# Bucket attention before two MLPs: parts of q and k made in place from loads to both partition halves, one-hot bucket rows in place of bit codes, marker column copied by ScalarE

**Trace summary.** The page is one execution under the profiler, slowest core; times in us unless marked ns, Lnnn a source line. Parts: engine busy times, 40 slices in busy tenths (PEclk is TensorE's granted clock), DMA queues, the critical chain, the costliest instruction groups (busy, mean ns, idle before and its releaser), DMA issues.

```text
span 760.6 us, 15584 instructions
## 1 busy us (share of the span) xinstructions
PE 696.5 (92%) x6240; PEld 616.2 (81%) x6240; DVE 425.9 (56%) x713; ACT 330.6 (43%) x586; POOL 323.9 (43%) x264
## 2 busy tenths in 40 slices
PE   7598778597979698999999999999999999999998
PEld 4376556474757477999999999999999999988886
DVE  6999687687869689444144635532433335764000
ACT  6544343434434453633536225645345354705100
POOL 5925344261709489545647400235535644240000
PEclk9689898888989798999999999999999999999999
DMA  4956675859494840100110000000110110401001
GB/s 154 222 141 156 171 167 141 215 124 228 110 226 102 210 116 24 53 32 29 43 39 28 1 1 1 28 29 28 53 31 28 34 50 0 166 1 69 28 28 41
DMA packets 34812, 63.67 MB, mean 84 GB/s; under 512 B 5872, under 2 KB 20032, under 8 KB 34752
## 3 DMA queue, kind: packets, MB, share of 16 engines
q1 hardware_dynamic: 34448, 62.78, 31.6%
q10 hardware_dynamic: 304, 0.07, 0.0%
HBM read 42.01 MB, written 3.19 MB: 59 GB/s over the span
## 4 chain that ended last, share of the span: by engine, by line
PE 64%; SPq 12%; DVE 7%; DMA 7%; POOL 5%; issue 2%; ACT 1%; ACTq 0%; POOLq 0%; DVEq 0%
PE pair_bank L1357 14%; PE pair_bank L1359 14%; PE pair_bank L1358 14%; PE bank L1357 6%; PE bank L1358 6%; PE bank L1359 6%; SPq L364 4%; DMA sq<-codes 4%; SPq L370 3%; PE pair_bank L1261 3%; PE bank L1279 3%; POOL hl L502 3%; SPq L347 2%; SPq L377 2%; POOL hl L482 2%
## 5 line engine op out<-in xcount | busy, mean ns | idle before, releaser
L712 ACT ACTIVATE prob<-pair_bank,ebias,escale 128x768 f32<-128x768 f32 x96 | 95.2, 992 | 144.8 <-DVE ebias L977 144.4
L1261 PE MATMUL pair_bank<-mk,sq 128*128 128x384 f32 x384 | 100.3, 389 | 29.0 <-ACT prob L712 28.1
L1261 PEld LDWEIGHTS pair_bank<-mk,sq 128*128 128x128 f32 x384 | 69.4, 208 | 65.2 <-ACT prob L712 46.7
L1123 DVE TENSOR_TENSOR u<-bank,u 128x384 f32<-128x384 f32 x80 | 44.4, 556 | 135.6 <-ACT u L672 126.8
L672 ACT ACTIVATE u<-pair_bank 128x384 f32<-128x384 f32 x120 | 58.8, 491 | 119.4 <-PE pair_bank L1359 119.3
L966 DVE TENSOR_REDUCE rowmax<-pair_bank 128x1 f32<-128x768 f32 x96 | 89.8, 935 | 15.0 <-PE pair_bank L1261 14.9
L1001 DVE STREAM_TRANSPOSE turned_p<-prob 128x768 f32<-128x768 f32 x96 | 93.0, 968 | 4.8 <-ACT prob L712 4.8
L1357 PE MATMUL pair_bank<-y_hi,g_hi 128*128 128x384 f32 x240 | 80.2, 334 | 0.0
L482 POOL TENSOR_TENSOR hl<-qk_raw,zeros 128x384 fp32r<-128x384 f32 x28 | 22.2, 826 | 116.2 <-DMA sq<-codes 116.2
L533 POOL TENSOR_TENSOR g_sum<-g_raw,g_raw 128x256 f32<-128x256 f32 x20 | 18.2, 912 | 118.1 <-PE bank L1359 109.9
L546 POOL TENSOR_TENSOR g_raw_lo<-g_raw,g_hi 128x768 fp32r<-128x768 f32 x20 | 38.2, 1909 | 64.6 <-ACT g_hi L672 64.6
(11 more groups left out here) (166 smaller groups left out, 1698.0 us busy)
## 6 DMA issues: line engine op xcount, KB each, us to landing
v_rep<-in_v SPq DMA_DIRECT2D x48, 192.0 KB, 4.7
sq<-hl SPq DMA_DIRECT2D x42, 192.0 KB
qk_raw<-in_qk SPq DMA_DIRECT2D x7, 768.0 KB, 6.9
mk<-hl SPq DMA_DIRECT2D x14, 384.0 KB
w_raw<-in_w SPq DMA_DIRECT2D x16, 256.0 KB, 5.9
inverse_all<-inverse_rows SPq DMA_DIRECT2D x16, 192.0 KB, 3.4
wo_raw<-in_wo SPq DMA_DIRECT2D x12, 256.0 KB, 3.7
out<-out_sb SPq DMA_DIRECT2D x12, 256.0 KB, 2.0
```

The lines of the kernel that those rows point to most:

```text
L712: act.activation(prob[k % 2][:, :].rearrange("p (c n) -> p c n", c=KC), pair_bank[k % 2][:, :, 0:HALF], ACT.Exp, bias=ebias[:, k:k + 1], s ...
L1123: dve.tensor_tensor(acc, src, acc, ALU.add).then_inc(done, 1)
L1261: mm = pe.matmul(pair_bank[k % 2][:, kc, 0:HALF], sq[hd][:, part, q0:q0 + 128], mk[hd][:, part, HALF * kc:HALF * kc + HALF], start=(part = ...
```

**Starting point.**

| what | before |
|---|---|
| time, median of 3 | 760.4 us (759.13 to 760.8) |
| the profiled execution's own time, and its span | 762.75 us, 760.6 us |
| TensorE (PE) busy | 696.5 us (92%) |
| weight loads (PEld) busy | 616.2 us (81%) |
| VectorE (DVE) busy | 425.9 us (56%) |
| ScalarE (ACT) busy | 330.6 us (43%) |
| GpSimd (POOL) busy | 323.9 us (43%) |
| granted TensorE clock, mean | 0.953 |
| busy between 140 and 180 us, of 40 us | PE 31.89, DVE 30.09, ACT 15.63, POOL 14.23, clock 0.87, DMA 0.71 |
| busy between 380 and 760 us, of 380 us | PE 376.46, DVE 152.93, ACT 156.78, POOL 122.58, clock 1.00, DMA 0.10 |

**Computes.**

```python
def _attn_ref(q, k, v, proj):                 # q, k, v: (2, 8, 768, 64), proj: (64, 6)
    B, H, S, D = q.shape
    q_bits = (np.einsum('bhsd,dk->bhsk', q, proj) > 0).astype(np.int64)
    k_bits = (np.einsum('bhsd,dk->bhsk', k, proj) > 0).astype(np.int64)
    powers = 2 ** np.arange(proj.shape[1])
    q_bucket = np.sum(q_bits * powers, axis=-1)
    k_bucket = np.sum(k_bits * powers, axis=-1)
    mask = q_bucket[:, :, :, None] == k_bucket[:, :, None, :]
    scores = 1.0 / np.sqrt(D) * np.matmul(q, k.transpose(0, 1, 3, 2))
    scores = np.where(mask, scores, -1000000000.0)
    scores = scores - np.max(scores, axis=-1, keepdims=True)
    attn = np.exp(scores)
    attn = attn / (np.sum(attn, axis=-1, keepdims=True) + 1e-09)
    return np.matmul(attn, v).astype(np.float32)
# x = attention output as (1536, 512); then
#   y = ((x @ w1) * (x @ w2)) @ w3 @ w_out                       (widths 1024, 1024, 512)
#   out = (sigmoid(y @ w_gate) * (y @ w_val)) @ w_out2           (widths 1536, 512)
```

**Modification.** A head n (0 to 15) is now prepared by itself. Its q and k are loaded twice, to partitions 0-63 and 64-127 of one of three raw buffers. One multiplication by a per-row scale (1/8 or 1, so that the softmax scale is in the operands) writes the high part straight into both halves of `sq` or `mk`; the low part is a subtraction in place on one half; one DMA doubles q's high part. The bits are made for each head; their codes are multiplied by a constant pattern (`hot`), which gives one row for each of the 64 buckets; ScalarE turns them into q rows (2^60 in the row of its bucket) and k rows (0 in its bucket, -1 elsewhere), and sums the k rows to find the buckets that have a key. Two marker columns go with the scores: one that keeps the row maximum at 0 where no key matches, and one that is 1 or 0 and is the exp's scale. The exp's bias is the negated maximum from VectorE's reduction, and ScalarE copies the marker column from PSUM to SBUF before the exp. The value products are spread over six steps in place of five, and the order of GpSimd's and ScalarE's work around the last pairs changes.

```diff
-CHUNKS = ((0, 4), (4, 9), (9, 14), (14, 19), (19, 24))
-EVACUATED = (3, 2, 0, 1)
+HEADS = 2 * PAIRS
+CHUNKS = ((0, 3), (3, 7), (7, 11), (11, 15), (15, 19), (19, 24))
+MARKS = 2
...
-        hl = at("hl", [128, 4, SEQ], F32R, a); a += 12 * KB
-        qk_raw = at("qk_raw", [128, 2, SEQ], F32, a); a += 6 * KB
+        qk_raw = [at(f"qk_raw{j}", [128, 2, SEQ], F32, a + 6 * j * KB) for j in range(3)]; a += 18 * KB
...
         def _(sp):
-            def load_qk(p):
-                at_least(sp, hl_ready, 4 * (p - 1))
-                sp.wait_ge(bits_done, p)
-                sp.dma_start(qk_raw[:, :, :], qk_d[p, :, :, :]).then_inc(qk_loaded, 16)
+            def load_raw(n):
+                if n > 2:
+                    split_done(sp, n - 3)
+                    sp.wait_ge(bits_done, n - 2)
+                head = slice(D * (n % 2), D * (n % 2) + D)
+                for rows in (UP, DOWN):
+                    sp.dma_start(raw(n)[rows, :, :], qk_d[n // 2, head, :, :]).then_inc(raw_loaded[n % 3], 16)
+            def double_q(n):
+                sp.wait_ge((q_hi_even, q_hi_odd)[n % 2], n // 2 + 1)
+                sp.dma_start(q_part(n, UP, 1).bitcast(F32), q_part(n, UP, 0).bitcast(F32)).then_inc(doubled[n % 2], 16)
...
-            def assemble(hd, p):
-                sp.wait_ge(s_done, STEPS * (p - 1) + QT * (hd + 1))
-                sp.wait_ge(hl_ready, 4 * p)
-                sp.wait_ge(q_codes_done, p + 1)
-                assemble_parts(hd)
-                assemble_k_codes(hd, p)
-                assemble_q_codes(hd, p)
...
         def _(pool):
-            def qk_split(p):
...
+            def q_high(n):
+                landed(pool, n)
+                free_of_scores(pool, n)
+                pool.tensor_tensor(q_part(n, ALL, 0), raw(n)[:, 0, :], q_scale[:, :].broadcast_to([128, SEQ]),
+                                   ALU.mult).then_inc(q_hi_odd, 1)
+            def k_high(n):
...
+            def k_low(n):
+                pool.wait_ge(k_hi_done, n)
+                pool.tensor_tensor(k_part(n, UP, 1), chunks(raw(n)[UP, 1, :]), k_part(n, UP, 0).bitcast(F32),
+                                   ALU.subtract).then_inc(k_lo_done, 1)
+            def q_low(n):
...
+            def odd_head(p):
+                q_high(2 * p + 1)
+                k_high(2 * p + 1)
+                k_low(2 * p + 1)
+                q_low(2 * p + 1)
+                if p > 0:
+                    mark_head(2 * p + 1)
+            def even_head(p):
+                k_high(2 * p + 2)
+                k_low(2 * p + 2)
+                q_low(2 * p + 2)
...
         def _(act):
             def exp(p, k):
                 s = STEPS * p + k
-                act.wait_ge(ebias_done, s + 1)
+                scored = pair_bank[k % 2]
+                act.wait_ge(max_done, s + 1)
+                copy(matched[:, k:k + 1], scored[:, 0, HALF + 1:HALF + 2]).then_inc(matched_kept, 1)
+                act.wait_ge(matched_kept, s + 1)
                 at_least(act, turned, s - 1)
-                act.activation(prob[k % 2][:, :].rearrange("p (c n) -> p c n", c=KC),
-                               pair_bank[k % 2][:, :, 0:HALF], ACT.Exp, bias=ebias[:, k:k + 1],
-                               scale=escale[:, k:k + 1], accum_out=rowsum[:, k:k + 1]).then_inc(exp_done, 1)
+                act.activation(chunks(prob[k % 2][:, :]), scored[:, :, 0:HALF], ACT.Exp, bias=least[:, k:k + 1],
+                               scale=matched[:, k:k + 1], accum_out=rowsum[:, k:k + 1]).then_inc(exp_done, 1)
+            def hot_q_rows(n):
...
+                act.activation(hot_q(n), hot_bank[UP, :, 0:HALF], ACT.Relu, scale=PEN).then_inc(hot_q_done, 1)
+            def hot_k_rows(n):
...
+                act.activation(k_part(n, DOWN, 1), hot_bank[DOWN, :, 0:HALF], ACT.Sign,
+                               accum_out=found[DOWN, n % 2, :, 0]).then_inc(hot_k_done, 1)
...
         def _(dve):
-                dve.tensor_reduce(rowmax[:, k:k + 1], pair_bank[k % 2][:, :, 0:HALF], AX.XY,
-                                  ALU.max).then_inc(max_done, 1)
-            def exp_scale(p, k):
-            def exp_bias(p, k):
...
+                dve.tensor_reduce(least[:, k:k + 1], pair_bank[k % 2][:, :, 0:HALF + 1], AX.XY, ALU.max,
+                                  negate=True).then_inc(max_done, 1)
...
+            # before the first scores: the pattern of the 64 buckets, `hot`
+            for side, parts in pieces:
+                for low, high, at0 in parts:
+                    dve.tensor_tensor(picked[:, low:high, :], pattern[:, low:high, :], chosen(at0, high - low),
+                                      ALU.mult).then_inc(pattern_set, 1)
...
+                dve.tensor_reduce(summed[:, side, :], picked[:, :, :].rearrange("p r b -> p b r"), AX.X,
+                                  ALU.add).then_inc(hot_set, 1)
...
         def _(pe):
             def scores(p, k):
...
-                        mm = pe.matmul(pair_bank[k % 2][:, kc, 0:HALF], sq[hd][:, part, q0:q0 + 128],
-                                       mk[hd][:, part, HALF * kc:HALF * kc + HALF],
+                        mm = pe.matmul(pair_bank[k % 2][:, kc, 0:HALF + MARKS], sq[hd][:, part, q0:q0 + 128],
+                                       mk[hd][:, part, kc, :],
...
+            def hot_rows(n):
...
+                for hf in range(2):
+                    rows = slice(D * hf, D * hf + D)
+                    pe.matmul(hot_bank[:, hf, 0:HALF], hot[rows, :, :], codes[n % 2][rows, :],
+                              start=True, stop=True).then_inc(hot_mm, 1)
...
             def pair(p):
                 for k in range(STEPS):
-                    if p == 0 and k == 3:
-                        bits(1)
                     if k + 2 < STEPS:
                         scores(p, k + 2)
                     elif p + 1 < PAIRS:
                         scores(p + 1, k + 2 - STEPS)
...
+                    if p + 1 < PAIRS:
+                        if k in (6, 10):
+                            hot_rows(2 * p + 2 + k // 10)
+                        if k == 7:
+                            bits(2 * p + 3)
+                        if k == 9 and p + 2 < PAIRS:
+                            bits(2 * p + 4)
                     if p > 0 and k < len(CHUNKS):
                         values(p - 1, *CHUNKS[k])
-                    if k == STEPS - 1 and p + 2 < PAIRS:
-                        bits(p + 2)
```

More of the change, by code:

```diff
@@ L56 @@
 SCALE = 1.0 / float(np.sqrt(D))
-PEN = float(2 ** 30)
+PEN = float(2 ** 60)
 WARM = (10, 14)
@@ L177, in build @@
         blocks = {B11: b11, T3: b12, T2: t2, T1: t1, B22: b22, B21: b21, T4: t4}
-        y_hi = {q: [at(f"y_hi{q}_{side}", [128, 2, HALF], F32R, XLO + off * KB)
-                    for side, off in enumerate((140 + 3 * q, (80, 83, 86, 89, 92, 95, 200)[q]))] for q in range(7)}
+        y_hi = {q: [at(f"y_hi{q}_{side}", [128, 2, HALF], F32R, XLO + int(off * KB))
+                    for side, off in enumerate((140 + 3 * q, (80, 83, 86, 89, 92, 95, 200.0625)[q]))] for q in range(7)}
         def y_raw(q, side):
@@ L307, in by_rows, with raw @@
             return tensor[:, p, :].rearrange("q (t i b) -> q t i b", i=ROWS, b=32)[:, :, i, :]
[L309 to L328, removed]
+        def raw(n):
+            return qk_raw[n % 3]
@@ new lines, in landed, with chunks, q_part, k_part @@
+        def landed(eng, n):
+            eng.wait_ge(raw_loaded[n % 3], 32 * (n // 3 + 1))
+        def chunks(ap):
+            return ap.rearrange("p (c n) -> p c n", c=KC)
+        def q_part(n, rows, part):
+            return sq[n % 2][rows, part, :]
+        def k_part(n, rows, part):
+            return mk[n % 2][rows, part, :, 0:HALF]
+        ALL, UP, DOWN = slice(0, 128), slice(0, D), slice(D, 2 * D)
+        def hot_q(n):
+            return chunks(sq[n % 2][DOWN, 1, :])
+        def free_of_scores(eng, n):
+            if n > 1:
+                eng.wait_ge(s_done, QT * (n - 1))
@@ L427, in load_pair @@
                 sp.dma_start(g_raw21[:, 0, :], src[tiles + 1, :, 0:BLK]).then_inc(g_loaded, 16)
-            for hd in range(2):
-                rows = slice(D * hd, D * hd + D)
-                sp.dma_start(qk_raw[rows, :, :], qk_d[0, rows, :, :]).then_inc((qk_first, qk_loaded)[hd], 16)
             def load_wo1(c):
                 sp.dma_start(wo1_raw[:, 2 * c:2 * c + 2, :], wo1_d[:, 2 * c:2 * c + 2, :]).then_inc(wo1_loaded[c], 16)
+            sp.dma_start(raw(0)[UP, :, :], qk_d[0, UP, :, :]).then_inc(raw_loaded[0], 16)
+            load_raw(1)
             load_wo1(0)
+            load_w3(0, 0)
+            double_q(0)
+            load_raw(2)
             load_wo1(1)
[L437 to L445, removed]
             load_w3(0, 1)
@@ L561, in x_sum, with x_sums_t3 @@
                     pool.tensor_tensor(x_raw(dst, side), x_raw(a, side), x_raw(b, side), op).then_inc(x_sums_done, 1)
+            def x_sums_t3():
+                pool.wait_ge(x_done, PAIRS)
+                for side in range(2):
```

(137 more changed lines are left out.)

342 lines of the change are left out of this document (164 added, 178 removed).

**After the run.** The kernel now needs 3.3% less time.

| | before | after |
|---|---|---|
| time, median of 4 | 759.76 us | 734.76 us (733.87 to 735.84) |
| ratio after to before, 95% interval | | 0.9672 (0.9650 to 0.9694) |
| profiled execution: own time, span | 762.75, 760.6 us | 735.35, 733.5 us |

The kernel became 25 us faster. The page of the profile after: the busy times, the granted clock in 40 slices, the shares of the chain that ended last.

A forecast was written before the change was run, and what follows sets the result against it. It took the attention pairs' loop of copies, GpSimd rounding and q and k load as the bound: 760.4 - 35 (seven pairs) - 2 (last) + 4 (start) + 2 (hand-over) = 729 us, 8 in 10 between 714 and 746 us.

The forecast's parts named there:

- Middle pairs from 34.8 to 29.8 us: Attention stage: without the copy, split and load loop a middle pair falls 5.0 us; seven pairs give 35 us.
- The reading behind the forecast: Attention's last pair, preparing no successor, needs 29.0 us from first exp to last; middle pairs should fall near that.
- 2.6 us a pair from the two small VectorE instructions: Attention steps: dropping instructions of 0.154 and 0.214 us saves 7 x 0.37 = 2.6 us a pair, where VectorE sets the pace.
- 3.4 us a pair of added work: Attention pairs: 1.5 us for bits made per head on TensorE, 0.9 for one-hot products, about 1 for ScalarE waits.
- The row behind the first: TensorE's bits per head: one more batch of two 0.75 us rounds, 1.5 us a pair.
- The way to a slower kernel: Attention: GpSimd and ScalarE, feeding scores in program order, stall each head; 36 us pairs, about 776 us; slower: chance 0.06.
- The last pair, 2 us less: End of attention: the last head pair becomes 2 us shorter.
- 4 us lost at the start: Kernel start: VectorE builds the one-hot pattern serially before the first scores, losing about 4 us.
- 2 us lost at the hand-over: Attention to first layer: GpSimd makes its last head's parts beside the first layer's operands, losing about 2 us.

**Why the prediction was right, and where it was off.**

The main cause of the gain is that a head pair no longer waits on a loop. Before, a pair lasted 34.8 us on average because splitting, eighteen copies into the score operands and the next q and k load took turns through single buffers. With the copies alone left out of the old kernel the time fell from 761.0 to 721.4 us, and with the same number and sizes of copies issued (into HBM) but nobody waiting for them it was 725.2 us at the same DMA share (0.74 against 0.72). So it is the dependency, not the traffic. The loss lay in one step of each pair, 7.5 to 10.0 us between two exps where the kernel without the copies took 2.7 to 2.8. In both of these variants the scores wait for no preparation at all, so they show what the whole dependency cost. Which link of the loop alone would have been enough, the waiting for the copies or the single q and k buffer, was not separated.

Point by point:

- **Middle pairs from 34.8 to 29.8 us, 35 us in seven pairs.** The sum came out, 243.3 us became 206.4, 36.9 us less, but seven times 5 us is not how it came about, and that part is luck. The 34.8 us were read at one pair. The first two pairs, 33.1 and 29.6 us before, gained 1 us together; the next four gained 4.9 to 6.8 us each; and the seventh, 39.9 us before, gained 11.6. The chain of waits of that pair runs from copies and splitting on through the load of the first MLP's weights, which stands behind the copies in the queue (it landed at 255.4 us, 1.3 us before the last pair's first exp). The reading behind the forecast, that the last pair shows what a pair costs when it prepares no successor, held: without the copies the old kernel's middle pairs took 28.1 to 28.6 us, against 29.0 read.
- **2.6 us a pair from the two small VectorE instructions.** Too large. Left out of the old kernel alone they gave 2.7 us in the whole kernel; put back into the new one alone they cost 9.5 us by the medians, at most 1.2 us a pair, and 0.9 us in each of the third to the seventh pair of the profile. The forecast counted seven steps at VectorE's pace, but once the loop is gone TensorE is the busiest engine of a pair (114.4 us of 120).
- **3.4 us a pair of added work: 1.5 for the second head's bits, 0.9 for the one-hot products, 1.0 for waits on ScalarE's new work.** Too large also. The row behind the first, 0.75 us for one product and two rounds of them, came mostly from the half-speed clock that followed each wait: a pair's bits took 1.5 us there, and 0.85 us at full clock in the old kernel without copies. In the new kernel each head's take 0.85 us, so a pair spends 1.7 us in place of 1.5, only 0.2 us more. One head's one-hot products take 0.44 us, 0.9 us a pair, as forecast. ScalarE's part was not measured by itself. For the three together there is an estimate: the new kernel's third to seventh pairs took 28.9 us, 29.8 with the two small instructions put back, and 28.4 in the old kernel without copies, which leaves about 1.5 us. This error of 1.9 us and the one above, 1.7 us, nearly cancelled.
- **The way to a slower kernel, GpSimd and ScalarE stalling each head, 776 us.** It did not happen: from 60 to 220 us TensorE waited 6.7 us in all. The forecast's sum for it is also off: 776 counts 1.2 us more in each of eight pairs, but the last pair took 29.0 us before, so 36 us in every pair would make 782 us.
- **The last pair, 2 us less.** 28.2 us became 25.1: 3.1 us.
- **4 us lost at the start, to the building of the one-hot pattern.** The size was near (13.35 to 19.25 us, 5.9 us), the reason wrong. VectorE had the pattern at 8.4 us, and its one-hot product ran only at 13.38. TensorE's product for the bits began at 8.77 us, when the projection had landed behind the doubled load of q and k; in the old kernel it began at 4.78 us. That is 4.0 of the 5.9 us. Behind it fourteen transposes that keep TensorE busy, the one-hot product, two evictions and the marker follow in turn: 10.5 us from the bits' product to the first exp, against 8.6 in the old kernel, the other 1.9 us. With the small loads put first, the q and k load held the bits' product until 11.59 us, and the first exp came at 22.1 us. VectorE also waited for the shift column, until 11.3 us, but the codes were ready at 11.96 us, 1.4 us before TensorE's transposes ended, so that wait held nothing.
- **2 us lost at the hand-over.** This is the term that was mis-sized most: 475.8 us from the last exp to the end became 482.8, 7.1 us more. It was the same in the new kernel with the small instructions put back and with the shift column loaded first (482.8 and 483.1 us), while three variants of the old one took 475.7 to 477.1 us. The traces show what stands there. GpSimd makes the sums of one operand (4.3 us) only after the last scores, where the old kernel had them made before, and its next instructions come later by that. So three of its long ones, not two, fall beside VectorE's four low parts, which take 9.43 us instead of 7.59, and VectorE's whole chain from the last exp on becomes 2.7 us longer. TensorE waits 4.3 us for it (0.5 us in the old kernel), and its next twelve products run at the half-speed clock, 4.0 us instead of 2.2. At the end of those the loss is 4.5 us. With two roundings taken off GpSimd the low parts took 7.60 us and the stretch was 1.8 us shorter. That the late sums are the reason was not tested by itself. The rest of the loss, 2.5 us, gathers evenly over the two MLPs, where sixty products took 10.48 us by the median in place of 10.40. All four kernels of the new form show it and none of the old form; no cause was found.

The sum: forecast 760.4 - 35 - 2 + 4 + 2 = 729 us; measured in the profiled executions 760.6 - 36.9 - 3.1 + 5.9 + 7.1 = 733.5 us. The ends gave back 7 us more than forecast, the larger share at the hand-over, and the pairs gained 3 us more.

The clock is a consequence of the waits here, not the first cause. From 100 to 220 us it was granted at 0.90 of full speed in the old kernel, and at 0.99 in the same kernel without the copies, where TensorE no longer stood idle. How much of a pair's loss was the slower work behind each wait, and how much the wait itself, was not separated. The Trainium skill, page "TensorE: Matmul & The Clock Gate", section "What's actually happening", knows only two levels, 1.2 GHz for an idle array and 2.4 GHz for a busy one; the 0.50 granted from 271 to 276 us, in and behind TensorE's 4.3 us wait at the hand-over (until 272.3 us), agrees with it.

**What to carry to other kernels.**

Look for a stretch that does not prepare a successor: its length, beside that of the stretches that do, gives the price of a loop before anything is changed. Take all of those stretches and not one: here they ran from 29.6 to 39.9 us. A cheaper step behind such a loop becomes a longer wait (0.4 us a step left out of the old kernel gave 2.7 us in all), and counts only once the loop is gone. Take the cost of a TensorE instruction from a row at the clock that it will run at, and cost the two ends of a kernel by who works beside whom there, not by engine totals. A wait that a profile shows costs nothing if the instruction that follows it had to queue behind something else anyway, as the first codes did.

**What the runs showed of the hardware.**

- The same products cost 0.85 us or 1.51 us. In the old kernel the bits of a pair ran from 185.99 to 187.5 us, right behind a 4.1 us wait, at the half-speed clock; without the copies, with TensorE kept busy, two overlapping rounds from 102.53 us ended at 103.38.
- Subtractions of VectorE with two inputs in SBUF and GpSimd's operations beside them take turns here, and the records of both grow. In the kernel after, the low parts of the sums (minimum, median and maximum ns in the first numbers) are:

```profile
L1063 DVE TENSOR_TENSOR x_sum_lo<-x_sum,x_hi x6: 949/2245/2586, 262.2 to 282.7; 128x768 fp32r<-128x768 f32 x6
```

  The fastest ran with GpSimd idle. GpSimd's own 128x768 subtraction took 1.86 us at 248.75 us and 2.52 us each from 263.29 us, beside them. The Trainium skill, page "SBUF — State Buffer", section "SBUF: two separate sides", has such a pair take turns at a shared port, the one that comes later blocked until the other's instruction ends. The trace agrees. The ends alternate, GpSimd's at 265.83 and 268.34 us, VectorE's at 266.64 and 269.15 us: VectorE ends 0.8 us after GpSimd, and GpSimd 1.7 us after VectorE, about what each takes alone (0.95 and 1.86 us). Each record holds the other's turn as well, so both look longer. What a VectorE subtraction costs then depends on its neighbour: 2.5 to 2.6 us beside one of 128x768, 1.5 us beside one of 128x256 (1.44 us).
- A copy of one column of 128 rows from PSUM by ScalarE takes 0.17 us (96 of them, 16.4 us), against 0.154 and 0.214 us for the two VectorE instructions on one column that it replaced.
